# Who splits the first dense expert's weights, and when the third token group is counted

## The diff under test

VectorE makes the corner and the lo parts of the two full tiles of the first matrix, piece by piece (`first_to_lo`), for the first dense expert only; piece 0 between the last unit's probabilities and its combination, piece 1 after it, pieces 2 and 3 after the first two hidden tiles. GpSimd first scales the gates of the last two units, then waits for all four and makes the second matrix's lo parts. `count_earlier(2)` moves from token tile 0, F tile 6 to token tile 1, F tile 1 of `down`, and VectorE makes the lo rows of the second last token tile (`rows_to_lo`) and the last group's gates after the last addition into `acc` and two slot marks, not before that addition.

```diff
@@ TensorE
                 if f % 2 == 0:
                     pe.wait_ge(w1_first, f // 2 + 1)
-                    pe.wait_ge(w_tail_done, f // 2 + 1)
...
-                    if c and (n, f) == ((0, 6) if c == LAST1 else (1, 4)):
+                    if c and (n, f) == ((1, 1) if c == LAST1 else (1, 4)):
                         count_earlier(c - 1)
@@ GpSimd
-                if isinstance(x, int) and x == 0:
-                    pool.wait_ge(w_hi_done, p + 1)
-                elif tail_apart:
+                if tail_apart:
...
-            for p in range(PIECES):
-                w1_to_lo(0, 0, p).then_inc(w1_first, 1)
-                if p < 2:
-                    scale_o(UNITS - 2 + p)
+            for u in range(UNITS - 2, UNITS):
+                scale_o(u)
+            pool.wait_ge(w1_first, PIECES)
             for p in range(PIECES):
                 w2_to_lo(0, 0, p)
@@ VectorE
+            def first_to_lo(p):
+
+                cols = slice(p * PF, (p + 1) * PF)
+                w_tail(0, 0, p, cols)
+                dve.tensor_tensor(w1_lo[0][:, :, cols], stage[:, p, 0:2 * PF].rearrange("p (k f) -> p k f", k=2),
+                                  w1_hi[0][:, 0:2, cols].bitcast(F32), ALU.subtract).then_inc(w1_first, 1)
...
             attend(i, 2, last_chunk=True)
-            w_tail(0, 0, 0, slice(0, PF))
-            attend(i, 3, last_chunk=True)
+            probabilities(i, 3)
+            first_to_lo(0)
+            combine(i, 3, last_chunk=True)
             denominator(i, 3)
-            w_tail(0, 0, 1, slice(PF, 2 * PF))
-            w_tail(0, 0, 2, slice(2 * PF, 3 * PF))
-            w_tail(0, 0, 3, slice(3 * PF, 4 * PF))
+            first_to_lo(1)
...
                 if f == 0:
                     make_x(UNITS // 4 - 1, 3)
+                if f < 2:
+                    first_to_lo(2 + f)
...
                         route(dve.tensor_tensor(hit[:, 0:2], below[:, 0:2, 0], first[:, 0:2], ALU.is_equal))
                         assert done[0] == SLOTS * LAST1 + HIT
-                        rows_to_lo(TILES - 2)
-                        gates_of(LAST1)
-                        assert done[0] == SLOTS * LAST1 + GATES
                     add_y(g, NT * c + n, n, prob[:, NT * c + n, e:e + 1])
...
             mark_slots(TILES - 3)
             mark_slots(TILES - 2)
+            rows_to_lo(TILES - 2)
+            gates_of(LAST1)
+            assert done[0] == SLOTS * LAST1 + GATES
```

## The computation

```python
def moe(x, p, w1, w2):                       # dense, 4 experts, F = 1024
    out = 0
    for e in range(4):
        out += p[:, e:e + 1] * (np.maximum(x @ w1[e], 0.0) @ w2[e])
    return out

def moe2(y, w_gate, w1, w2, capacity):       # routed, 8 experts
    expert = np.argmax(y @ w_gate, axis=1)
    for i in range(N):                       # a token's slot is the count of
        e = expert[i]                        # earlier tokens of its expert
        if counts[e] < capacity:
            disp[e, counts[e]] = y[i]; counts[e] += 1
    ...
```

## Where the time went without the edit

| what | before |
| --- | --- |
| time, median of 3 (lowest to highest) | 586.78 us (586.61 to 587.22) |
| profiled execution: time, span | 584.91 us, 583.0 us |
| TensorE matmul busy | 566.0 us (97%) |
| VectorE, ScalarE, GpSimd busy | 305.6, 217.8, 182.7 us |
| mean granted TensorE clock | 0.997 of full speed |
| corner of piece 0 on VectorE, at 68.16 us | 1.52 us |
| the corners of pieces 1 to 3 on VectorE, from 75.53 us | 2.72 us |
| first product of the dense experts, at | 71.65 us |
| `down` of the first block starts, at | 86.31 us |

### One profiled run, no edit

How to read it: one execution, slowest core, us unless ns; L and a number is a source line. 1 busy time by engine, 2 the same in 40 slices (tenths; PEclk the granted TensorE clock), 3 DMA queues, 4 the chain that set the end, 5 groups by cost and what they waited for, 6 DMA issues and landing times.

```text
span 583.0 us, 11166 instructions
## 1 busy us (share of the span) xinstructions
PE 566.0 (97%) x4237; PEld 553.6 (95%) x4237; DVE 305.6 (52%) x700; ACT 217.8 (37%) x472; POOL 182.7 (31%) x195
## 2 busy tenths in 40 slices
PE   9999989999999999999999999999999998999996
PEld 9878779999999999999999999999989998999995
DVE  8699863332332332232232235877745688955572
ACT  6756641230231231231131131231326476736440
POOL 4377573110110110110110110241325346644522
PEclk9999999999999999999999999999999999999998
DMA  8887539901101101101100110111223767662600
GB/s 236 220 211 215 209 91 341 383 37 49 49 0 51 49 6 43 49 11 40 49 16 33 49 28 23 51 42 67 75 83 106 265 232 262 250 225 77 233 17 17
DMA packets 22137, 65.47 MB, mean 112 GB/s; under 512 B 3402, under 2 KB 11699, under 8 KB 21968
## 3 DMA queue, kind: packets, MB, share of 16 engines
q1 hardware_dynamic: 20176, 60.83, 31.9%
q0 software_dynamic: 1920, 4.07, 1.9%
HBM read 54.02 MB, written 13.01 MB: 115 GB/s over the span
## 4 chain that ended last, share of the span: by engine, by line
PE 82%; DVE 4%; DMA 3%; issue 3%; POOL 1%; ACT 1%; POOLq 0%; SPq 0%; DVEq 0%; ACTq 0%
PE bank L629 28%; PE bank L646 9%; PE bank L648 9%; PE bank L647 9%; PE bank L634 5%; PE bank L632 5%; DMA stage<-w_moe 3%; PE bank L839 3%; PE bank L838 3%; PE bank L837 2%; PE bank L531 1%; PE bank L580 1%; PE bank L557 1%; PE bank L797 1%; PE bank L565 1%
## 5 line engine op out<-in xcount | busy, mean ns | idle before, releaser
L963 ACT ACTIVATE h_hi<-bank 128x384 fp32r<-128x384 f32 x192 | 94.1, 490 | 285.6 <-PE bank L634 285.2
L1458 DVE SCALAR_TENSOR_TENSOR h_lo<-bank,h_hi 128x384 fp32r<-128x384 f32 x192 | 106.3, 556 | 121.4 <-ACT h_hi L963 121.2
L629 PE MATMUL bank<-xt_hi,w_hi_even 128*128 (+2 forms) x192 | 64.0, 333 | 2.2 <-DVE w_hi_even L1399 1.4
L629 PE MATMUL bank<-xt_hi,w_hi_odd 128*128 128x384 f32 (+2 forms) x192 | 63.4, 330 | 0.5 <-DVE acc L1664 0.5
L629 PE MATMUL bank<-xt_lo,w_hi_even 128*128 (+2 forms) x192 | 62.8, 327 | 0.0
L629 PE MATMUL bank<-xt_hi,w_lo_even 128*128 (+2 forms) x192 | 62.8, 327 | 0.0
L1467 DVE SCALAR_TENSOR_TENSOR acc<-bank,prob,acc 128x320 f32 (+1 forms) x36 | 19.8, 551 | 81.1 <-PE bank L648 80.9
L629 PE MATMUL bank<-xt_lo,w_hi_odd 128*128 128x384 f32 (+2 forms) x192 | 61.8, 322 | 0.0
L629 PE MATMUL bank<-xt_hi,w_lo_odd 128*128 128x384 f32 (+2 forms) x192 | 61.7, 322 | 0.0
L646 PE MATMUL bank<-w_hi_odd,h_hi 128*128 128x320 f32 x192 | 59.9, 312 | 0.0
L646 PE MATMUL bank<-w_hi_even,h_hi 128*128 128x320 f32 x192 | 59.5, 310 | 0.3 <-DVE h_lo L1458 0.3
(11 more groups left out here) (224 smaller groups left out, 1325.2 us busy)
## 6 DMA issues: line engine op xcount, KB each, us to landing
stage<-w_moe SPq DMA_DIRECT2D x48, 704.0 KB, 5.5
x_slot<-slot_rows SPq DMA_DIRECT2D x27, 193.0 KB, 6.1
kvq<-kvq_tok SPq DMA_DIRECT2D x10, 516.0 KB, 6.2
slot_rows<-empty_row SPq DMA_DIRECT2D x1, 4632.0 KB, 21.2
qk_pair<-qk_pair_t SPq DMA_DIRECT2D x24, 192.0 KB, 4.0
sig<-o_tok SPq DMA_DIRECT2D x4, 480.0 KB, 5.0
out<-empty_row SPq DMA_DIRECT2D x2, 960.0 KB, 18.4
wg_rows<-w_gate_rows SPq DMA_DIRECT2D x1, 1280.0 KB, 8.4
```

The source lines that it names most:

```text
L629: pe.matmul(dst, wk[w][:, k, cols], xk(k), start=(n == 0), stop=False)
L963: act.activation(h_hi[:, f, :], banks[f % len(banks)][:, 0:BLOCK], ACT.Relu).then_inc(h_hi_done, 1)
L1458: dve.scalar_tensor_tensor(h_lo[:, f, :], banks[f % len(banks)][:, 0:BLOCK], 0.0, h_hi[:, f, :].bitcast(F32), ALU.max, ALU.subtract).then_ ...
```

## Timing with the edit

About level: a run takes 0.39% less time than it did.

| | before | changed |
| --- | --- | --- |
| time, median (lowest to highest) | 587.00 us (586.61 to 587.40, 4 runs) | 584.64 us (583.98 to 585.56, 4 runs) |
| profiled execution: time, span | 584.91, 583.0 us | 585.56, 583.7 us |
| mean granted TensorE clock | 0.997 | 0.995 |
| VectorE, GpSimd busy | 305.6, 182.7 us | 303.4, 177.2 us |

The ratio is 0.9961, with a 95% interval of 0.9942 to 0.9980. A second comparison, 12 runs against 23, gave medians of 583.85 and 585.25 us, ratio 0.9965 (0.9946 to 0.9983). The ratios differ a little from the quotients of the medians (0.9960 and 0.9976 here). The change makes the kernel faster by 0.2% to 0.6%.

A forecast was written before the change was run, and what follows sets the result against it. The prediction took TensorE, 97% busy, to bound the kernel, so only its waits could be won. It summed 0.5 (first expert) + 0.7 (counts) + 0.75 (last addition) = 1.95 us, to 584.8 us, range 584.0 to 585.9.

The forecast's parts named there:

- The counts behind three more F tiles: Last dense block: TensorE's 0.72 us wait for the one-hot rows goes, as three F tiles (1.3 us) lie between; 0.7 us.
- The last addition ahead of the lo rows and gates: Last dense block: the last transposes wait 1.18 us for the addition behind rows_to_lo and the gates; 0.75 us goes.
- The first expert: First dense expert's block: GpSimd's lo part and the load behind it start earlier, so the block ends about 0.5 us earlier.
- The failed step: First block: the load of the next expert's piece, released by GpSimd's first lo part, starts about 0.5 us earlier.
- The sum: First block, VectorE: from rden near 74.0, three first_to_lo (3.15 and 0.4), two hidden tiles (0.9), x_tok (0.5): 78.9.
- Two terms: First block, in VectorE's total: rden ending near 74.0 us, and three first_to_lo at 3.15 plus 0.4 us for sharing.
- The mechanism behind the forecast: First block: ScalarE and VectorE, in order behind the 5.46 us load, hold the last two hidden tiles, not the products.
- The rival, GpSimd and VectorE in each other's way: First block: VectorE's four pieces end 1.5 us later, load 1 us later; part of the 587.0 us case (within 0.2%: 0.13).
- The second rival, a wait for the slot rows' loads: Last dense block: this wait takes back its earlier end; part of the same 587.0 us case (within 0.2%: 0.13).

## Review

### Why the prediction was right

The forecast was 584.8 us, 1.98 us less than the 586.78 us that stood there; measured were 584.64 us, 2.36 us less than 587.00 us, and 1.40 us less by the medians of a second comparison with more runs (583.85 against 585.25 us, ratio 0.9965). That ratio is 2.05 us of 585.25. The total was right. The 1.5 us of the last dense block came about as argued, the gain in the first block by something else: so far as the total rests on that part, it was luck.

**The main cause: TensorE's two waits in the last dense block are gone or short.** The stretch from the transposes in that block to the products ahead of the routed experts took 33.29 us before and 31.79 us after, 1.50 us less, and 1.53 us less with only this block's edits put into the kernel before. That kernel took 584.14 us against 586.62 us, and the interval of its ratio, 0.9948 to 0.9990, does not contain 1. The forecast was 1.45 us. By parts:

- *The counts behind three more F tiles: 0.7 us forecast, 0.86 us measured* with that edit alone. TensorE waited 0.72 us for the one-hot rows; now they are ready when it comes (418.53 against 419.03 us), so no wait is put in its place. The rest, 0.14 us, is not told apart by a row.
- *The last addition ahead of the lo rows and gates: 0.75 us forecast, 0.67 us measured* (1.53 less 0.86). TensorE's wait ahead of the last transposes fell from 1.18 to 0.44 us, which is a difference of 0.74. What was put behind the addition had slack, as forecast. The slots marked for the last tile are a little late now, 0.16 us.

**The first expert: a gain of 0.5 us was forecast; the stretch from the last unit's scores to the first addition became 0.8 and 1.4 us shorter in two profiles of the changed kernel, for another reason.** With the first expert's edits alone it was 0.4 us shorter, as TensorE's clock fell there, and the time, 585.28 against 586.62 us, is no proof of a gain by itself (interval of the ratio 0.9962 to 1.0003). The failed step is that the load of the next expert's first piece starts 0.5 us earlier. Counted from the last unit's scores it was issued at 14.07 us before and at 14.11 us after, so 0.04 us later. The sum had VectorE done with its fourth piece at 78.9 us; it was done at 79.57 us. Two terms were too small: rden ended at 74.30 and not 74.0 us, as the probabilities waited 0.26 us for TensorE's scores once the corner ahead of them was gone; and the three remaining pieces took 3.9 us, not the 3.55 us with which they stood in the sum, with one subtraction at 1.10 us beside GpSimd's scaling and short gaps between operations. GpSimd's first part then took 1.58 instead of 1.79 us; before, x_tok, which reads two SBUF operands, still ran on VectorE when it started, and after the change only instructions with one operand in PSUM did.

What made the block end sooner is that the load itself took 4.59 and 4.02 us, against 5.46 us. The mechanism behind the forecast, that this load and the two engines in order behind it hold the end of the block and not the products, was right where the clock stays, as the changed kernel's own trace shows: ScalarE waited 3.24 us for the load and read it from 85.86 us, the lo parts of the last two hidden tiles, in order behind it, started at 87.59 and 88.63 us, and TensorE, which had come to `down` 1.30 us earlier than before (17.89 against 19.19 us after the scores; forecast 1.9), waited 0.45 and 0.28 us for them. With the load read behind the block these waits were gone, but there the clock had fallen and TensorE came to `down` 1.59 us later, so that run is no second proof.

**The rival, GpSimd and VectorE in each other's way, was real, but the change avoids it.** It was put at 1.5 us for the case that VectorE is slowed. With GpSimd let in one piece at a time, so that it works beside VectorE, VectorE's fourth piece ended 3.15 us later, the stretch grew by 1.59 us, and the time was 586.41 us, no better than before the change (ratio 0.9999). That GpSimd waits for all four pieces is thus what lets VectorE do a piece in 1.15 us. The Trainium skill, page "SBUF — State Buffer", section "Who interferes with whom", says that a VectorE instruction with two SBUF inputs contends with a GpSimd instruction that reads SBUF, and that the contended pair of ports is an exclusive lock. The trace agrees: beside GpSimd's subtractions the corner (two SBUF inputs) took 1.68 us instead of 0.42 and ended only 0.28 us after GpSimd's instruction, while `h_lo`, with one input in PSUM, stayed at 0.55 us. The 1.57 us of x_tok before the change, beside a subtraction of GpSimd, and its 0.49 us after, with none beside it, fit the same rule.

**The second rival, a wait for the slot rows' loads, did not come.** The transposes of the loaded slots start without idle time in the changed kernel too.

**Why profile and time differ.** The profile of the changed kernel ended 0.7 us after the one of the kernel before. The stage of the routed experts took between 144.56 and 147.73 us in eight profiles with the same code there, and the time to the last unit's scores 66.86 to 70.07 us. Each spread is larger than the whole effect. In the changed kernel's own profile a weight load of 6.93 us and a clock of 0.65 over 4 us took back what had been won: 147.73 us in that stage against 144.73. The changed kernel profiled once more took 145.08 us there, and the kernel with the last-block edits alone 144.56 us. So the loss came with that execution; that the change has no part in it at all is not shown by so few profiles.

### What to carry to other kernels

Where an engine waits for something small, see what its producer does in between and put behind it whatever has slack: two such moves of a few lines brought 1.5 us here. When work goes from GpSimd to VectorE, see which of its instructions read two SBUF operands and let the two engines take turns there: side by side the corner took 1.68 us instead of 0.42, and the block 1.59 us more. And when the effect is smaller than the spread of the runs (3.9 us in 12 runs of the changed kernel, on 584), cut the trace at marks that all variants share; a stretch that TensorE bounds repeated to 0.05 us, where the times needed dozens of runs.

### What was not expected of the hardware

- TensorE's clock fell after a wait of 1.90 to 1.91 us in two of five profiles with the new split (0.60 and 0.54 over the next 3 to 4 us, levels 2.4 and 1.2 GHz mixed), and stayed at 1.00 in the other three. It cost 1.66 and 1.59 us. Before the change the wait there was split, 1.41 and 0.84 us with work between, and the clock did not fall in three profiles of that code. So the change trades two shorter waits for one longer, after which the clock can fall. With the fall the stretch was 23.28 and 23.21 us: most of the block's gain was gone, but it was no longer than the 23.66 us of before. Two profiles of five are no proof of a rate.
- A load of 704 KB, issued 14.1 us after the last unit's scores in both, took 5.33 to 5.46 us with one split of the work ahead of it (three profiles) and 4.0 to 4.59 us with the other (five, one of them with the load issued 3.9 us sooner). Nothing in these runs says why.
- The same weight loads in the routed experts took 4.2 us (before, issued at 486.66 and read from 490.84 us) and 6.93 us (changed kernel) in single executions. The piece behind it took 7.02 us in the kernel before, so 6.93 us is not long in itself; it came for the piece that ScalarE needed first.
